# Local attention values over four PSUM banks, with a rearranged prologue, in an attention and two-layer MLP kernel

### What is the reference?

```python
out_d = sm_attn(q_d, k_d, v_d)                 # q, k, v averaged over 4 tokens
out_up = np.repeat(out_d, 4, axis=2)
mask = np.abs(pos[:, None] - pos[None, :]) < 4
attn = softmax(np.where(mask, scale * q @ k.T, -1e9))
x = heads_to_columns(out_up + attn @ v)        # 2304 x 512
h = x @ w_in1;  x = (h * (1.0 / (1.0 + np.exp(-h)))) @ w_out1
h = x @ w_in2;  y = np.where(h > 0.0, h, np.exp(np.minimum(h, 0.0)) - 1.0) @ w_out2
```

### Which lines change?

- The local values of a unit are written in one run of 96 products behind the pooled ones, for both head pairs j, instead of 48 ahead of and 48 behind them. j = 0 writes banks 6 and 7 as before; j = 1 writes banks 2 and 3 (units 0 and 1) or 0 and 1 (later units), each in columns from 288 on. Waits on these banks are added, and the maximum of the second half of the second matrix is spread only once unit 2 has been taken.
- Maxima of the first matrix: VectorE took chunks 0, 2, 4, 6 and 7 and now takes 4 and 6; ScalarE takes the others. VectorE does them before it takes the values of unit 1.
- The spread of the tokens' maximum and their scale now come ahead of those of the weights, and chunk 0 of the first matrix is split in two halves, with pieces of the tokens in between; the first hidden product waits for the first half alone.
- 40 products of 256 columns on the identity stand in TensorE's prologue ahead of the two spreads, where there were 4 between them.
- The rows of v for pooling come in one transfer per pair instead of two. The loads of the windows have moved to a function outside of the queue's, unchanged.

```diff
@@ -314,17 +315,22 @@
                               src[0:SPH, c:c + SPH], start=(kh == 0), stop=(kh == 1),
                               skip_group_check=True)

-        def pe_local_values(pe, u, j):
+        def value_bank(u, j):
+            return pt_bank if j == 0 else y_bank1[0] if u < 2 else h_bank1[0]
+
+        def pe_local_values(pe, u):

             par = u % 2
             for g in range(GROUPS):
-                for side in range(2):
-                    k0, c0 = QUAD * (2 * j + side), O_COL * j + QS * g
-                    for h in range(2):
-                        r = slice(HD * h, HD * h + HD)
-                        mm = pe.matmul(psum[r, pt_bank + side, c0:c0 + QS], v_loc[k0:k0 + KS, par, g, r],
-                                       turned_l[par][k0:k0 + KS, GROUPS * h + g, 0:QS], start=True, stop=True,
-                                       skip_group_check=True)
+                for j in range(2):
+                    for side in range(2):
+                        k0 = QUAD * (2 * j + side)
+                        for h in range(2):
+                            r = slice(HD * h, HD * h + HD)
+                            mm = pe.matmul(psum[r, value_bank(u, j) + side, O_COL + QS * g:O_COL + QS * g + QS],
+                                           v_loc[k0:k0 + KS, par, g, r],
+                                           turned_l[par][k0:k0 + KS, GROUPS * h + g, 0:QS], start=True, stop=True,
+                                           skip_group_check=True)
             return mm

         def pe_values(pe, u, hf):
...
@@ -335,13 +341,17 @@
             pe.wait_ge(turned_sb, TURNS * u + TURNS)
             if u:
                 pe.wait_ge(o_used, TAKES * u)
-            pe_local_values(pe, u, 0).then_inc(first_valued, 1)
+            if u < 2:
+                pe.wait_ge(masked, 2)
+            else:
+                pe.wait_ge(h_used, FC * (u // 2))
+                if u == 3:
+                    pe.wait_ge(w_all_max, OUT1_B + 1)
             for n in range(DSTEPS):
                 if hf == 0:
                     pe.wait_ge(v_pooled, pair_of(u, par, n) + 1)
                 pe_pooled_values(pe, u, n)
-            pe.wait_ge(first_valued, u + 1)
-            pe_local_values(pe, u, 1).then_inc(valued, 1)
+            pe_local_values(pe, u).then_inc(valued, 1)

         def dve_pool(dve, u, hf):

...
@@ -474,7 +484,7 @@
             rows = [v_raw_first[pair][0:SPH, :, f, :] for f in range(FACTOR)]
-            pool.wait_ge(vraw_in[pair], 32)
+            pool.wait_ge(vraw_in[pair], 16)
             pool.tensor_tensor(rows[0], rows[0], rows[1], ALU.add).then_inc(v_halved, 1)
...
@@ -599,7 +609,7 @@
-        MAX_BY_DVE = [(0, 0), (0, 2), (0, 4), (0, 6), (0, 7), (1, 4), (1, 5)]
+        MAX_BY_DVE = [(0, 4), (0, 6), (1, 4), (1, 5)]
...
@@ -690,6 +700,8 @@
         def pe_weight_spread(pe, n):
             pe.wait_ge(w_max_done, n + 1)
+            if n == OUT1_B:
+                pe.wait_ge(o_used, TAKES * 3)
             pe_spread(pe, W_SPREAD_BANK[n], w_top[:, n:n + 1]).then_inc(w_spread, 1)
...
@@ -805,10 +817,8 @@
             dve.tensor_reduce(x_col(XMAX), x_all[:, :, bass.ds(T * t, T)], AX.XY, ALU.max,
                               apply_absolute_value=True).then_inc(x_max, 1)

-        def dve_split(dve, layer, n, t, bank=h_bank1[0]):
-
-            T, xs = (TILE1, xs1) if layer == 0 else (TILE2, xs2)
-            src = x_all[:, :, bass.ds(T * t, T)]
+        def dve_x_scale(dve, layer, n, bank):
+
             dve.wait_ge(x_spread, n + 1)
             dve.tensor_reduce(x_col(XALL), psum[:, bank, 0:P], AX.X, ALU.max).then_inc(x_all_max, 1)
             dve.wait_ge(x_all_max, n + 1)
...
@@ -819,8 +829,10 @@
+
+        def dve_h_scales(dve, layer, n):
+
             w_inv, w_scale = (w_scl[:, IN2 if layer else IN1, c:c + 1] for c in (WREC, WSCALE))
-
             dve.tensor_scalar(x_col(HINV), x_col(XREC), w_inv, 0.5 if layer == 0 else 1.0,
                               ALU.mult, ALU.mult)
...
@@ -828,10 +840,56 @@
             dve.wait_ge(x_scale_steps, NSCALE * n + 3)
             dve.tensor_scalar(x_col(GSCL), x_col(XSCALE), w_scale, HSHIFT,
                               ALU.mult, ALU.mult).then_inc(x_scale_steps, 1)
-            for j, cs in enumerate(xs_pieces(n)):
-                dve.wait_ge(x_hi, xs_count(n, j))
-                dve.scalar_tensor_tensor(out=xs[:, 1, cs], in0=src[:, cs], scalar=x_col(XSCALE),
-                                         in1=xs[:, 0, cs], op0=ALU.mult, op1=ALU.subtract).then_inc(xs_ready, 1)
+
+        def dve_x_lo(dve, layer, n, t, j):
+
+            T, xs = (TILE1, xs1) if layer == 0 else (TILE2, xs2)
+            src, cs = x_all[:, :, bass.ds(T * t, T)], xs_pieces(n)[j]
+            dve.wait_ge(x_hi, xs_count(n, j))
+            dve.scalar_tensor_tensor(out=xs[:, 1, cs], in0=src[:, cs], scalar=x_col(XSCALE),
+                                     in1=xs[:, 0, cs], op0=ALU.mult, op1=ALU.subtract).then_inc(xs_ready, 1)
+
+        def dve_split(dve, layer, n, t, bank=h_bank1[0]):
+
+            dve_x_scale(dve, layer, n, bank)
+            dve_h_scales(dve, layer, n)
+            for j in range(len(xs_pieces(n))):
+                dve_x_lo(dve, layer, n, t, j)
+
+        def half_chunk(ap, half):
+            return ap.rearrange("p (c n) -> p c n", c=KC)[:, :, P * half:P * half + P]
+
+        def dve_first_split(dve):
+
+            dve_x_scale(dve, 0, 0, y_bank1[0])
+            dve_weight_scale(dve, IN1)
+            dve.wait_ge(w_scale_steps, 3 * IN1 + 3)
+            dve_h_scales(dve, 0, 0)
+            dve_x_lo(dve, 0, 0, 0, 0)
+            scale = w_scl[:, IN1, WSCALE:WSCALE + 1]
+            for half, hi, lo in ((0, w_first_hi, w_first_lo), (1, w_hi, w_lo)):
+                dve.wait_ge(hi, 1)
+                dve.scalar_tensor_tensor(out=half_chunk(half_words(0, 1, 0), half), in0=half_chunk(chunk(region[2], 0), half),
+                                         scalar=scale, in1=half_chunk(half_words(0, 0, 0), half),
+                                         op0=ALU.mult, op1=ALU.subtract).then_inc(lo, 1)
+                if half == 0:
+                    for j in range(1, KC):
+                        dve_x_lo(dve, 0, 0, 0, j)
+
+        def act_first_split(act):
+
+            src = x_all[:, :, 0:TILE1]
+            act.wait_ge(x_scale_steps, 3)
+            for j in range(KC):
+                if j == 1:
+                    wait_raw(act, 0, 0)
+                    act.wait_ge(w_scale_steps, 3)
+                    act.activation(half_chunk(half_words(0, 0, 0), 0), half_chunk(chunk(region[2], 0), 0), ACT.Copy,
+                                   scale=w_scl[:, IN1, WSCALE:WSCALE + 1]).then_inc(w_first_hi, 1)
+                cs = slice(j, j + 1)
+                act.activation(xs1[:, 0, cs], src[:, cs], ACT.Copy, scale=x_col(XSCALE)).then_inc(x_hi, 1)
+            act.activation(half_chunk(half_words(0, 0, 0), 1), half_chunk(chunk(region[2], 0), 1), ACT.Copy,
+                           scale=w_scl[:, IN1, WSCALE:WSCALE + 1]).then_inc(w_hi, 1)

         def act_split(act, layer, n, t):

...
@@ -853,7 +911,9 @@
             pieces = xs_pieces(n)
-            if fresh and f % FG == 0:
+            if fresh and layer == 0 and f < FG:
+                pe.wait_ge(w_first_lo if f == 0 else w_lo, 1)
+            elif fresh and f % FG == 0:
                 wait_weight(pe, 2 * layer, f // FG)
...
@@ -1003,27 +1078,11 @@
                 raw = v_raw_first[2 * par + j] if u < 2 else v_raw
                 if u >= 2:
                     sp.wait_ge(v_pooled, pair)
-                for kh in range(2):
-                    sp.dma_start(raw[0:SPH, kh], v_rows[pair, :, kh]).then_inc(vraw_in[2 * par + j], 16)
...
+                sp.dma_start(raw[0:SPH], v_rows[pair]).then_inc(vraw_in[2 * par + j], 16)
...
@@ -1107,17 +1166,22 @@
             pe_scores(pe, 1, LOCAL, 0)
+            pe_keep_warm(pe, 6)
             for n in range(TURNS):
                 pe_turn(pe, 0, n)
+            pe_keep_warm(pe, 6, [pt_bank])
             for i in range(DSTEPS):
                 pe_scores(pe, 1, i, 0)
             pe_values(pe, 0, 0)
+            pe_keep_warm(pe, 10)
             for n in range(TURNS):
                 pe_turn(pe, 1, n)
+            pe.wait_ge(expd, nth(1, DSTEPS - 1) + 1)
+            pe_keep_warm(pe, 6, s_banks[:1])
             pe_values(pe, 1, 0)
+            pe_keep_warm(pe, 12)
+            pe_x_spread(pe, 0, y_bank1[0])
             pe_weight_spread(pe, 0)
-            pe_keep_warm(pe, WARM_TURN)
-            pe_x_spread(pe, 0, y_bank1[0])
             pe_keep_warm(pe, WARM_SPLIT)

...
@@ -1178,20 +1242,15 @@
             dve_values(dve, 0)
-            dve_weight_max(dve, 0, 0)
+            dve_weight_max(dve, 0, 4)
             dve_part_max(dve, 0, 0)
+            dve_weight_max(dve, 0, 6)
             dve_values(dve, 1)
-            dve_weight_max(dve, 0, 2)
             dve_part_max(dve, 0, 1)
             dve_part_max(dve, 0, 2)
```

(63 more changed lines are left out.)

### What did one profiled run look like?

The page is one execution under the profiler, slowest core; times in us unless marked ns, Lnnn a source line. Parts: engine busy times, 40 slices in busy tenths (PEclk is TensorE's granted clock), DMA queues, the critical chain, the costliest instruction groups (busy, mean ns, idle before and its releaser), DMA issues.

```text
span 885.9 us, 21193 instructions
## 1 busy us (share of the span) xinstructions
PE 846.1 (96%) x8733; PEld 571.0 (64%) x8733; DVE 496.2 (56%) x1135; ACT 391.2 (44%) x883; POOL 40.0 (5%) x62
## 2 busy tenths in 40 slices
PE   5588989999999999999999999999999999999998
PEld 4466768878778777787887765464554554554553
DVE  7789685473783766826626665074273371461640
ACT  2476354465452533615325564172272361551640
POOL 5000010010010110101000000000000000000000
PEclk9999999999999999999999999999999999999999
DMA  8913242515204232010000400000000000000000
GB/s 240 348 23 106 69 153 62 180 55 193 80 6 139 55 97 65 19 46 5 3 1 29 162 1 1 36 1 13 24 0 12 24 0 24 12 0 24 13 5 33
DMA packets 36627, 52.23 MB, mean 59 GB/s; under 512 B 3776, under 2 KB 19392, under 8 KB 36544
## 3 DMA queue, kind: packets, MB, share of 16 engines
q1 hardware_dynamic: 36544, 51.05, 18.2%
HBM read 46.32 MB, written 4.72 MB: 58 GB/s over the span
## 4 chain that ended last, share of the span: by engine, by line
PE 83%; DVE 10%; ACT 3%; issue 3%; DMA 1%; SPq 0%; DVEq 0%; ACTq 0%
PE psum L865 36%; PE psum L968 21%; PE psum L916 19%; PE psum L325 3%; DVE gs L892 1%; DVE region L682 1%; DVE xs_words L428 1%; PE psum L313 1%; PE psum L278 1%; DVE g_words L356 1%; DVE g_words L902 1%; DVE w_max L634 1%; PE psum L262 1%; ACT region L677 1%; PE psum L300 1%
## 5 line engine op out<-in xcount | busy, mean ns | idle before, releaser
L865 PE MATMUL psum<-xs_words,region 128*128 128x288 f16 (+1 forms) x2688 | 386.5, 303 | 12.3 <-DVE gs L892 10.1
L865 PEld LDWEIGHTS psum<-xs_words,region 128*128 128x128 f16 x2688 | 259.1, 98 | 131.2 <-DVE gs L892 13.4
L916 PE MATMUL psum<-g_words,region 128*128 128x288 f16 x1536 | 196.0, 286 | 1.2 <-DVE region L682 1.2
L968 PE MATMUL psum<-region,g_words 128*128 128x512 f16 x864 | 188.3, 379 | 0.0
L916 PEld LDWEIGHTS psum<-g_words,region 128*128 128x128 f16 x1536 | 148.4, 98 | 38.2 <-DVE region L682 1.5
L968 PEld LDWEIGHTS psum<-region,g_words 128*128 128x128 f16 x864 | 84.6, 98 | 100.2
L949 DVE TENSOR_SCALAR region<-region 128x384 f32<-128x384 f32 x96 | 34.6, 360 | 136.6 <-ACT region L940 136.6
L940 ACT ACTIVATE region<-psum,x_scl 128x384 f32<-128x384 f32 x96 | 55.8, 581 | 62.1 <-PE psum L865 62.1
L955 DVE SCALAR_TENSOR_TENSOR region<-region,x_scl 128x384 f32<-128x384 f32 x96 | 59.4, 619 | 11.6 <-ACT g_words L882 0.5
L977 ACT ACTIVATE region<-psum,x_scl 128x512 f32<-128x512 f32 x18 | 12.3, 682 | 111.0 <-PE psum L968 111.0
L875 ACT ACTIVATE act<-psum,x_scl 128x288 f32<-128x288 f32 x64 | 32.0, 500 | 59.8 <-PE psum L865 59.8
(11 more groups left out here) (99 smaller groups left out, 600.4 us busy)
## 6 DMA issues: line engine op xcount, KB each, us to landing
x_all<-in_w_out SPq DMA_DIRECT2D x16, 512.0 KB, 6.9
x_all<-in_w_in SPq DMA_DIRECT2D x16, 512.0 KB, 4.9
region<-in_w_out SPq DMA_DIRECT2D x10, 512.0 KB, 7.9
region<-in_k_t SPq DMA_DIRECT2D x8, 582.0 KB, 7.0
region<-in_q_t SPq DMA_DIRECT2D x16, 288.0 KB, 5.0
out<-region SPq DMA_DIRECT2D x18, 256.0 KB, 2.0
region<-in_w_in SPq DMA_DIRECT2D x8, 512.0 KB, 9.7
region<-in_v_win SPq DMA_DIRECT2D x64, 60.0 KB, 2.0
```

Source lines behind the costliest of these rows:

```text
L865: mm = pe.matmul(dst, w[:, a, f // FG, c, P * (f % FG):P * (f % FG) + P], xs[:, b, c, :], start=(c == 0 and (a, b) == (0, 0)), stop=(c == ...
L916: mm = pe.matmul(dst, w_out1_parts[:, a, d, f, :], g1[:, b, f, :], start=(f == 0 and (a, b) == (0, 0)), stop=(f == FC - 1 and (a, b) == PA ...
L968: mm = pe.matmul(dst, g2[:, b, f, P * o:P * o + P], w_out2_parts[:, a, f, :], start=(f == 0 and (a, b) == (0, 0)), stop=(f == FC - 1 and ( ...
```

### How fast was the old version?

| | before |
|---|---|
| median of 3 runs | 888.8 us (887.77 to 888.89) |
| the profiled execution | 887.65 us, span 885.9 us |
| TensorE (PE) busy | 846.1 us, 96% |
| VectorE (DVE) busy | 496.2 us, 56% |
| ScalarE (ACT) busy | 391.2 us, 44% |
| chain that ended last, by engine | PE 83%, DVE 10%, ACT 3%, issue 3%, DMA 1% |
| granted TensorE clock | 0.999 |

### What was expected?

TensorE was taken to bound the kernel from about 90 us, and a serial chain through VectorE, ScalarE and weight loads before the first gate. 888.8 - 7.3 (values) - 4.0 (prologue) = 877.5 us, range 871.5 to 884.0.

### What happened to the run time?

Run time went down by 0.93%.

| | before | after |
|---|---|---|
| median | 889.1 us (887.8 to 893.2, 8 runs) | 881.6 us (877.7 to 884.9, 8 runs) |
| ratio | | 0.9907, 95% interval 0.988 to 0.9935 |
| profiled execution | 887.65 us, span 885.9 us | 883.38 us, span 881.6 us |
| TensorE busy | 846.1 us | 844.3 us |
| mean granted clock | 0.999 | 0.998 |

The kernel became faster by 0.9%, 7.5 us between the medians, and its executions spread over 7 us. The profiled one lies above its median, so it tells where time goes more than how much. Three points in the traces divide the span: the first activation of the first hidden product ("the first gate"), the spread of tile 1's token maximum at the end of tile 0, and the end.

The account below looks back on a forecast made before the run.

Parts of the forecast that it names:

- the local values in TensorE's stream: 96 small products per unit on eight tiles and four banks: about 1.0 us for 1.64, 14 units, 7.3 us saved net.
- the redesigned prologue: Serial chain to the first gate: first activation at 42.0 us instead of 45.99, 4.0 us saved.
- the products on the identity: Prologue: 0.21 us each with 256 columns, half at 2.4 GHz; they fill waits and count for nothing either way.
- The rival, a rate set by the 64 columns of weights that each product loads: Local products: rate set by weight columns loaded, not number of tiles, so nothing saved in the stream; no separate chance given.
- A fifth taken back by the other engines: TensorE's stream: busy VectorE and ScalarE take back about a fifth of 9.1 us, leaving 7.3 us.
- a weight chunk: Prologue: chunks land late, so VectorE's maximum of chunk 6 may delay the second unit by about 1 us.
- the scale: Prologue: after unit values at 31.5, token maxima 0.8 us, spread and scale 2.0 us, it stands at 34.3 instead of 41.1.
- ScalarE's part: Prologue, before its first activation: ScalarE owes some 7.7 us (tokens 1.8, four splits 4.5, one sum 1.2).
- The granted clock of 1.00: Prologue before the change: the granted clock shows 1.00 although identity products of 0.21 us each indicate 1.2 GHz.

### Why was the prediction right, and what in it was wrong?

The prediction was 877.5 us: 7.3 us from the local values in TensorE's stream, 4.0 us from the redesigned prologue, nothing for the products on the identity. Measured were 881.6 us, inside its range of 871.5 to 884.0, and the way it said. One of the two terms was about right, and the range was wide enough to hold the loss of the other: 7.5 us were gained where 11.3 were forecast.

**The local values carry the whole gain.** This is the main cause of the outcome: with the new order and banks of the local values alone, in the old prologue, the kernel took 879.6 us, ratio 0.9903 (0.9883 to 0.9923), where the full change took 881.6, ratio 0.9907 (0.988 to 0.9935). Against their own baselines of 889.2 and 889.1 us that is 9.6 and 7.5 us. The reasoning was that 96 small products on four tiles of the array took 17 ns each while the local score products, on eight tiles, took 10 ns, so that eight tiles and four banks should bring about 1.0 us for 1.64. The trace of the changed kernel has:

```profile
101.82 1.15 PE L330 MATMUL psum<-turned_l,region 30*64 30x24 f32 x96
102.90 4.58 PE L976 MATMUL psum<-g_words,region 128*128 128x288 f16 x36
```

1.08 us for the 96, 11 ns each, and 0.56 us less per unit than before for the values as a whole. From the end of tile 0 to the end of the kernel 781.2 us became 774.3, 6.9 us for 12 units, 0.58 each. The Trainium skill, page "TensorEngine Tiling (Array Packing)", section "Tiling Modes", says that tiles of 32 rows by 64 columns are eight and that different ones can load weights and multiply in parallel; by that the trace agrees, with 17 ns for four in turn and 11 for eight. The rival, a rate set by the 64 columns of weights that each product loads, is out: those are the same in both. Eight tiles and four banks came together, and no run has the one without the other. The local score products reach 10 ns on eight tiles with two banks, which speaks for the tiles; that is argued, since their form is another.

**A fifth taken back by the other engines: near by luck.** The forecast was 0.65 us for each of 14 units, less a fifth for VectorE and ScalarE, 7.3 us. A unit gave 0.58 us behind tile 0, as its 96 products took 1.08 us where 1.0 was forecast, and two units gave nothing; two errors stand in for the fifth. TensorE's waits for VectorE's gates in the whole kernel are 11.0 us where they were 10.1, so next to nothing was taken back in the stream. But the units 2 and 3 gave nothing: the spread of the second half's maximum now waits until VectorE has taken unit 2, and TensorE stood there for 1.54 us (1.25 us with the values alone) against the 1.1 us that the two units save.

**The prologue: 4.0 us forecast, none gained.** The first gate was forecast at 42.0 us instead of 45.99 and came at 46.89. In the profiled executions the step that failed is the sentence that the products on the identity fill waits and count for nothing. With them TensorE stood for 3.96 and 3.11 us with no semaphore to wait for, the second time inside the run of local products on which the prologue hangs, and VectorE took the values of unit 1 at 35.44 us instead of 29.45. VectorE was done with its own last maximum, started at 31.18 us, 3.0 us before that.

The rest of the chain was forecast well. Without those products the values of unit 1 were taken at 30.88 us, 1.4 us later than before, since VectorE now waits for a weight chunk ahead of them (the forecast had about 1 us); the scale stood at 34.7 us (34.3 forecast), and the first gate came at 42.23 us, in another execution at 43.29. ScalarE's part was put at 7.7 us, though its three items (1.8, 4.5 and 1.2) add up to 7.5; it took 7.5. The granted clock of 1.00 that the forecast set beside products at 1.2 GHz was no measurement, as that trace has no clock record ahead of 41.45 us.

But the stops are not the whole of the missing 4.0 us. Even the two executions with a gate at 42.23 and 43.29 us had spans of 876.7 and 876.3 us, where the values alone in the old prologue had 877.5: most of the earlier gate is lost again behind it, 59.2 to 60.3 us from the gate to tile 1's spread for 58.9. And in the medians nothing of it is left, as the last paragraph of this section says.

What stops TensorE is the loading of code. Four readings bear on it. With the same number of added products, each 8 columns wide instead of 256, both stops stayed, in the same places (after the 85th of 96 products) and 3.96 and 4.23 us long, so their places go with the count of instructions; 250 instructions stand between the two. With the first matrix's loads held back to 21 us, they shrank to 0.87 and 0.27 us, in one execution. The traces hold the packets of the queue that brings code, and each of these six stops ends 1.35 to 1.59 us after the end of one (in the changed kernel, packets ending at 23.19 and 33.58 us, TensorE going on at 24.69 and 34.93). With 28 of the products in the kernel before, the profiled execution had the two packets in by 18.40 and 26.46 us, and there was no stop, though the loads were all queued. So a late packet makes the stop. That the loads ahead of it make it late fits the run with held loads, but why the packets came early in that last one is open. The page of the changed kernel, as that of each of the others, shows the queue:

```profile
q8 instruction: 61, 1.00, 0.5%
```

61 packets with 1.00 MB, 16 KB each. The Trainium skill, page "Runtime: NRT & Kernel Launch", section "Instruction fetch mechanics", says that code is refilled in blocks of 16 KiB, 256 instructions, while the block before runs; the size of the packets and the 250 instructions agree with it. It calls the cost mostly hidden; in this prologue the measurement decides, with up to 4.2 us a block.

**Two losses that the sum had not.** Behind the prologue, tile 0 took 60.4 us from the first gate to the next token maximum where it took 58.7. After the 2.28 us in which TensorE stands for VectorE's probabilities, its clock was granted at 0.5 for about 3.4 us in the changed kernel, and twelve products of the hidden layer took 3.09 us where they took 1.64. In two executions of one kernel, with and without that fall, the stretch took 60.28 and 59.23 us. Before the change, and with the values alone, the clock did not fall there; the same stand of 2.28 and 2.27 us was there, so the fall hangs on more than its length, and what that is stays open.

**What stays open.** Without the added products the profiled prologues were 3.8 and 2.7 us shorter than before, and still the median of that kernel was 881.2 us (876.8 to 882.5), no better than the full change and 1.6 us above the values alone (879.6), a difference within the intervals of the two ratios. Its gate moved one for one with the landing of the last weight chunks (VectorE's wait for chunk 6 ended 1.06 us later, the gate came 1.06 us later), on which the new order leaves it no slack. Whether later landings, clock falls or stops make its slower executions, of 881 to 882.5 us, no trace here shows. It is shown that the redesigned prologue as a whole gave no gain that could be measured on top of the values, and that the products alone cost: put into the kernel before, 28 of them made it slower, 892.35 us against 889.2, ratio 1.0042 (1.002 to 1.0065). Where that time goes is not seen, since the profiled execution was the fastest of ten and had no stop.

### What carries over to other kernels?

Small products can gain from going round all tiles and several banks in turn: the new order and banks together made 96 of them a third faster, once per unit in a stream that TensorE bounds, and that was all of the gain. Filler products are not free where TensorE waits: they count as instructions, and they can move a stop for code into the run on which everything hangs. Before rebuilding a serial chain, look for what it will hang on next, here the landing of the last weight chunks, since that sets the floor and brings its variation with it.

### What did the runs show of the hardware?

- TensorE can stand for 3 to 4 us without any wait in the program, inside a run of equal products, in the same place in two kernels with equal instruction counts. Six such stops ended 1.35 to 1.59 us after the end of a 16 KB packet on the queue that brings code. In the one execution with fewer transfers queued they were shorter: 0.87 us for 3.96, and 0.27 for 3.11.
- The granted clock read 1.00 all through the prologue before the change while the ten products of 256 columns at 38.48 us took 2.34 us, 0.21 us each at a steady pace, 1.2 GHz. The trace has no clock record ahead of 41.45 us, so that 1.00 is no measurement. With 28 products added to that kernel the records begin at 27.15 us and give 0.5 from 30.56 to 40.80 us, in which ten such products took the same 2.34 us. Ahead of the first record the time of a known product tells the clock.
- With those 28 products in the prologue, 48 local products took 0.91 us instead of 1.49.
- The clock fell to 0.5 for about 3.4 us behind one stand of 2.28 us in some executions and not in others of the same kernel, at a price of about 1 us.
